# Combine weights turned into rows inside the last tile, and two second-layer matrices with homes of their own that load at the last down product

**Profile.** How to read it: one execution, slowest core, us unless ns; L and a number is a source line. 1 busy time by engine, 2 the same in 40 slices (tenths; PEclk the granted TensorE clock), 3 DMA queues, 4 the chain that set the end, 5 groups by cost and what they waited for, 6 DMA issues and landing times.

```text
span 671.1 us, 12604 instructions
## 1 busy us (share of the span) xinstructions
PE 612.7 (91%) x4799; PEld 553.9 (83%) x4799; DVE 413.2 (62%) x816; ACT 375.6 (56%) x830; POOL 210.6 (31%) x179
## 2 busy tenths in 40 slices
PE   2935997999999999999999999999999999987984
PEld 2725997999999998999999999998999999975263
DVE  8787775575767676766766676857675443343122
ACT  1645663566756575575657575747575757752021
POOL 5151652333333333243333333333333223331000
PEclk9977996999999999999999999999999999998798
DMA  9970030403030404040404040403000029975238
GB/s 299 334 226 4 7 125 1 131 23 109 9 122 2 131 1 130 1 130 1 130 2 131 1 130 1 130 1 116 15 15 5 11 81 400 398 257 190 93 114 267
DMA packets 43125, 71.75 MB, mean 107 GB/s; under 512 B 4144, under 2 KB 29744, under 8 KB 43056
## 3 DMA queue, kind: packets, MB, share of 16 engines
q1 hardware_dynamic: 43056, 70.84, 31.8%
HBM read 61.39 MB, written 4.72 MB: 99 GB/s over the span
## 4 chain that ended last, share of the span: by engine, by line
PE 81%; DVE 7%; ACT 4%; DMA 3%; issue 2%; POOL 1%; SPq 0%; DVEq 0%; POOLq 0%; ACTq 0%
PE hb L1077 29%; PE yb L1092 27%; PE ab L947 3%; PE ab L923 3%; PE ab L917 3%; PE ab L935 3%; DVE zs L1313 2%; DMA over_att<-w_dram 2%; PE ab L959 2%; PE yb L1211 1%; PE hb L1238 1%; PE pb L1102 1%; PE ab L887 1%; DMA rT<-r_by_channel_dram 1%; PE pb L1111 1%
## 5 line engine op out<-in xcount | busy, mean ns | idle before, releaser
L626 POOL TENSOR_TENSOR g_lo<-ang,g_hi 128x384 fp32r<-128x384 f32 x128 | 133.1, 1040 | 359.9 <-ACT g_hi L759 359.9
L1077 PE MATMUL hb<-x_hi,win 128*128 128x384 f32 x768 | 228.4, 351 | 16.1 <-DVE x_lo L1521 12.9
L1092 PE MATMUL yb<-wout,g_hi 128*128 128x384 f32 x768 | 197.8, 338 | 0.0
L1077 PEld LDWEIGHTS hb<-x_hi,win 128*128 128x128 f32 x768 | 143.0, 191 | 27.0 <-DVE x_lo L1521 13.3
L754 ACT ACTIVATE ang<-hb 128x384 int32<-128x384 f32 x128 | 62.7, 490 | 154.1 <-PE hb L1077 153.7
L1528 DVE SCALAR_TENSOR_TENSOR ang<-ang,hb 128x384 f32<-128x384 int32 x128 | 70.7, 553 | 121.8 <-ACT ang L754 121.7
L1092 PEld LDWEIGHTS yb<-wout,g_hi 128*128 128x128 f32 x768 | 139.3, 190 | 0.3
L1077 PE MATMUL hb<-x_lo,win 128*128 128x384 f32 x384 | 130.2, 339 | 0.0
L1092 PE MATMUL yb<-wout,g_lo 128*128 128x384 f32 x384 | 129.4, 337 | 0.0
L1536 DVE SCALAR_TENSOR_TENSOR ang<-ang,hb 128x384 f32<-128x384 f32 x128 | 70.1, 548 | 70.6 <-ACT ang L767 70.6
L765 ACT ACTIVATE ang<-ang 128x384 f32<-128x384 f32 x128 | 67.2, 525 | 29.6 <-DVE ang L1528 29.5
(11 more groups left out here) (242 smaller groups left out, 698.1 us busy)
## 6 DMA issues: line engine op xcount, KB each, us to landing
over_att<-w_dram SPq DMA_DIRECT2D x8, 1536.0 KB, 12.7
zs<-zs_dram SPq DMA_DIRECT2D x16, 384.0 KB, 3.2
zp<-zp_dram SPq DMA_DIRECT2D x16, 384.0 KB, 3.9
kT<-k_by_channel_dram SPq DMA_DIRECT2D x16, 384.0 KB, 5.0
rT<-r_by_channel_dram SPq DMA_DIRECT2D x16, 384.0 KB, 6.6
over_win<-w_dram SPq DMA_DIRECT2D x4, 1536.0 KB, 12.9
over_wout<-w_dram SPq DMA_DIRECT2D x4, 1536.0 KB, 8.0
v_tok<-v_by_token_dram SPq DMA_DIRECT2D x16, 288.0 KB, 3.1
```

The source lines that it names most:

```text
L626: g.tensor_tensor(g_lo[(T * NF + f) % RING][:, :], ang[f % 2][:, :], g_hi[(T * NF + f) % RING][:, :].bitcast(F32), ALU.subtract).then_inc( ...
L1077: last = t.matmul(hb[f % 2][:, 0:TT], win[:, f, w, k, :], x[:, k, :], start=(n == 0), stop=(n == 3 * DK - 1))
L1092: last = t.matmul(yb[c][:, 0:DM], gx[(T * NF + f) % RING][:, c * P:(c + 1) * P], wout[:, f, w, :], start=(f == 0 and n == 0), stop=(f == N ...
```

**Old kernel.**

- time, median of 3 runs: 672.28 us (672.05 to 675.18)
- the profiled execution: its own time / its span: 672.84 us / 671.1 us
- PE busy: 612.7 us (91%)
- DVE busy: 413.2 us (62%)
- ACT busy: 375.6 us (56%)
- POOL busy: 210.6 us (31%)
- granted TensorE clock, whole span: 0.966
- granted clock, 602.0 to 612.3 us: 0.83
- granted clock, 619 to 623 us: 0.50
- granted clock, 623 to 631.6 us: 0.65
- granted clock, 631.6 to 649 us: 1.00

**Computes.**

```python
def _moe_ref(x, w_in, w_out):                 # x: 3072 x 384
    h = x @ w_in
    g = h * np.cos(h)
    return g @ w_out

def _moe2_ref(x, phi, w1, w2):                # phi 384x32, w1 8x384x1024, w2 8x1024x384
    logits = x @ phi
    d = np.exp(logits - logits.max(0, keepdims=True))
    d /= d.sum(0, keepdims=True) + 1e-09
    slot_input = (d.T @ x).reshape(E, S_per_e, D)
    for e in range(E):
        h = np.maximum(slot_input[e] @ w1[e], 0.0)
        slot_out[e] = h @ w2[e]
    c = np.exp(logits - logits.max(1, keepdims=True))
    c /= c.sum(1, keepdims=True) + 1e-09
    return c @ slot_out.reshape(n_slots, D)
```

**Patch.** The division is moved into slot 13 of the last tile on VectorE (behind that slot's gate), the five transposes into slot 14 on TensorE (behind its down product), and the copies of their result into the start of slot 15 on ScalarE; the rows now overwrite the combine weights themselves (`cT` is a view of `c_all`). The two second-layer matrices get homes of their own (`home_a`, `home_b`): the first is loaded after the last down product, right behind the matrix that was already loaded there, and the second once the last tile's logits and sums are through (`add_full`, `cexp_done`). Small buffers of the end (`h1`, `h1T`, `pick`, `so_rep`, `so4`) take the homes of the first-layer matrices instead, so the first ReLU and the clearing of `pick` wait for both halves of the first half of the experts.

```diff
--- before.py
+++ after.py
@@ -119,6 +119,7 @@
 POST_SLOT = 2
 
 HALF = DM // 2
+ROWS_SLOT = NF - 2
 PAIRS_OUT = NT * CH // 8
 EARLY_CT = (NT - 1) * CH // 4
 
@@ -194,6 +195,8 @@
         alpha = sb("alpha", [CS, 1])
         tile_max = sb("tile_max", [CS, 1])
         tile_sum = sb("tile_sum", [CS, 1])
+        csum = sb("csum", [P, (NT - 1) * CH])
+        crcp = sb("crcp", [P, (NT - 1) * CH])
 
 
 
@@ -224,12 +227,11 @@
         ctok = sb("ctok", [P, CH, NS], where=body)
         dtok = sb("dtok", [P, CH, NS], where=body)
         cmax = sb("cmax", [P, CH], where=body)
-        csum = sb("csum", [P, (NT - 1) * CH], where=body)
-        crcp = sb("crcp", [P, (NT - 1) * CH], where=body)
-
-
-        BEFORE_ATTENTION = 3 * DK * TT + 2 * TT + 2 * RING * TT + CH * DM + P + 2 * CH * NS + 8 + 2 * 24
-        TAIL = NT * CH // 4 * P + 4 * DM + DK * E * 32 + (2 + CH) * NS + 3 * 8 + P + 4 * EF + 8 * E * SPE
+
+
+        LAYERS = 2 * DK * TT + 2 * TT + 2 * RING * TT
+        BEFORE_ATTENTION = LAYERS + DK * EF
+        SMALL = DK * E * 32 + DM + (2 + CH) * NS + 3 * 8 + P
 
         u_cols = sb("u_cols", [P, QUADS, PAIRS, 2], where=body)
         mask = sb("mask", [P, P], where=body)
@@ -266,11 +268,9 @@
         over_win = [sb(f"over_win{j}", [P, DK * EF], where=tail) for j in range(NSTAGE)]
         over_wout = [sb(f"over_wout{j}", [P, DK * EF], where=tail) for j in range(NSTAGE)]
 
-        cT = sb("cT", [P, NT * CH // 4, P], where=tail)
-        so_rep = sb("so_rep", [P, DM], where=tail)
+        home_a = sb("home_a", [P, DK * EF], where=tail)
         siT = sb("siT", [P, DK, E, 32], where=tail)
         si = sb("si", [NS, DM], where=tail)
-        so4 = sb("so4", [P, 2, DM], where=tail)
         merge = sb("merge", [CS, NS], where=tail)
         max_row = sb("max_row", [1, CH, NS], where=tail)
         max_slot = sb("max_slot", [1, NS], where=tail)
@@ -278,17 +278,26 @@
         neg_all = sb("neg_all", [CS, 1], where=tail)
         alpha_all = sb("alpha_all", [CS, 1], where=tail)
         lE = sb("lE", [CS, P], where=tail)
-        pick = sb("pick", [P, 2, 4, E, SPE], where=tail)
-        h1 = sb("h1", [P, 2, EF], where=tail)
-        h1T = sb("h1T", [P, 2, EF // P, P], where=tail)
-        sb("over_post", [P, BEFORE_ATTENTION - TAIL], where=tail)
+        sb("over_layers", [P, LAYERS - DK * EF - SMALL], where=tail)
+        home_b = sb("home_b", [P, DK * EF], where=tail)
         over_att = [sb(f"over_att{j}", [P, DK * EF], where=tail) for j in range(6)]
         tail.close()
+
+
+        late = ExitStack()
+        sb("under_late", [P, 2 * NSTAGE * DK * EF + BEFORE_ATTENTION], where=late)
+        so_rep = sb("so_rep", [P, DM], where=late)
+        so4 = sb("so4", [P, 2, DM], where=late)
+        pick = sb("pick", [P, 2, 4, E, SPE], where=late)
+        h1 = sb("h1", [P, 2, EF], where=late)
+        h1T = sb("h1T", [P, 2, EF // P, P], where=late)
+        late.close()
+        cT = c_all[:, :, :].rearrange("p (m c) n -> p m (c n)", c=4)
 
         HOMES = over_att[:4] + [over_win[0], over_wout[0], over_win[1], over_wout[1],
                             over_win[2], over_wout[2], over_win[3], over_wout[3]]
         w1 = [[HOMES[4 * g + j][:, :].rearrange("p (k n) -> p k n", n=EF) for j in range(4)] for g in range(2)]
-        w2_homes = [HOMES[8:], over_att[4:] + over_att[:2]]
+        w2_homes = [HOMES[8:], over_att[4:] + [home_a, home_b]]
         w2 = [[w2_homes[g][j][:, :].rearrange("p (f n) -> p f n", n=DM) for j in range(4)] for g in range(2)]
 
         ob = [HOMES[4 + n][:, :].rearrange("p (a c n) -> p a c n", a=2, n=DM) for n in range(PAIRS_OUT)]
@@ -556,9 +565,10 @@
                 sp.wait_ge(y_step, (NT - 1) * NF + per * (n + 1))
                 load(1 - n // 2, 2 * (n % 2) + 1)
 
-            sp.wait_ge(h_exp_full, 2)
-            for j in range(2, 4):
-                load_w2(1, j)
+            load_w2(1, 2)
+            sp.wait_ge(add_full, 1)
+            sp.wait_ge(cexp_done, 1)
+            load_w2(1, 3)
             for half in range(2):
                 cols = slice(half * HALF, (half + 1) * HALF)
                 for n in range(PAIRS_OUT):
@@ -646,6 +656,7 @@
 
             pool.wait_ge(y_step, NT * NF)
             g.memset(siT[:, :, :, :], 0.0).then_inc(cleared, 1)
+            pool.wait_ge(h_exp_full, 2)
             g.memset(pick[:, :, :, :, :], 0.0).then_inc(picked, 1)
             pool.wait_ge(picked, 1)
 
@@ -791,10 +802,18 @@
                 act.wait_ge(w_in[i], 16 * (NF // NSTAGE) if i < NSTAGE else 16)
                 a.copy(weights_part(i, HI), weights_part(i, LO, True)).then_inc(w_hi, 1)
 
+            def early_rows():
+                act.wait_ge(ct_full, 1)
+                a.copy(cT[:, 0:4, :], ab[0][:, :].rearrange("p (m n) -> p m n", n=P)).then_inc(ct_read, 1)
+                act.wait_ge(ct_full, 2)
+                a.copy(cT[:, 4:EARLY_CT, :], ab[1][:, 0:(EARLY_CT - 4) * P].rearrange("p (m n) -> p m n", n=P)).then_inc(ct_read, 1)
+
             def tile_steps(mid, late):
                 for slot in range(SLOTS):
                     if late is not None and slot == LAG - 1:
                         mlp_out(late)
+                    if mid == NT - 1 and slot == ROWS_SLOT + 1:
+                        early_rows()
                     for T, q, step in quads_at(mid, slot):
                         attention_out(T, q, step)
                     mlp(mid, slot)
@@ -823,11 +842,6 @@
 
 
             high(NT - 1, NF - 1)
-            act.wait_ge(ct_full, 1)
-            a.copy(cT[:, 0:4, :], ab[0][:, :].rearrange("p (m n) -> p m n", n=P)).then_inc(ct_read, 1)
-            act.wait_ge(ct_full, 2)
-            a.copy(cT[:, 4:EARLY_CT, :], ab[1][:, 0:(EARLY_CT - 4) * P].rearrange("p (m n) -> p m n", n=P)).then_inc(ct_read, 1)
-
             act.wait_ge(y_step, NT * NF)
             act.wait_ge(pb_full, (NT - 1) * POST_USES)
             for c in (0, 2):
@@ -1123,6 +1137,20 @@
                         last = t.matmul(pb[NS * c:NS * (c + 1), 0:DM], dtok[:, c, :], x2[:, c, :], start=True, stop=True)
                     last.then_inc(pb_full, 1)
 
+            def chunks_to_rows(m, bank, at):
+                return t.transpose(bank[:, at * P:(at + 1) * P], c_all[:, 4 * m:4 * m + 4, :].rearrange("p c n -> p (c n)"), ident[:, :])
+
+            def early_rows():
+                for b in range(2):
+                    wait(pe, ab_read[b], NT - 1, uses_per_tile(b), 0)
+                pe.wait_ge(c_ready, 1)
+                for m in range(4):
+                    last = chunks_to_rows(m, ab[0], m)
+                last.then_inc(ct_full, 1)
+                for m in range(4, EARLY_CT):
+                    last = chunks_to_rows(m, ab[1], m - 4)
+                last.then_inc(ct_full, 1)
+
             def tile_steps(mid, late):
                 for slot in range(SLOTS):
                     if slot < LAG and late is not None:
@@ -1132,6 +1160,8 @@
                     mlp_down(mid, slot - LAG)
                     for T, q, step in quads_at(mid, slot):
                         attention(T, q, step)
+                    if mid == NT - 1 and slot == ROWS_SLOT:
+                        early_rows()
                     if late is not None:
                         post(late, slot - POST_SLOT)
 
@@ -1144,16 +1174,6 @@
                 tile_steps(T, T - 1 if T else None)
 
 
-            def chunks_to_rows(m, bank, at):
-                return t.transpose(bank[:, at * P:(at + 1) * P], c_all[:, 4 * m:4 * m + 4, :].rearrange("p c n -> p (c n)"), ident[:, :])
-
-            pe.wait_ge(c_ready, 1)
-            for m in range(4):
-                last = chunks_to_rows(m, ab[0], m)
-            last.then_inc(ct_full, 1)
-            for m in range(4, EARLY_CT):
-                last = chunks_to_rows(m, ab[1], m - 4)
-            last.then_inc(ct_full, 1)
             for f in range(NF - LAG, NF):
                 mlp_down(NT - 1, f)
 
@@ -1565,6 +1585,18 @@
                     wait(dve, post_done, T, 1, 0)
                     v.tensor_scalar(slot_sum, slot_sum, alpha[:, 0:1], tile_sum[:, 0:1], ALU.mult, ALU.add).then_inc(post_done, 1)
 
+            def divide(chunks, chain_, done):
+
+                n = chunks.stop - chunks.start
+                v.tensor_reduce(csum[:, 0:n], c_all[:, chunks, :], X, ALU.add).then_inc(chain_, 1)
+                dve.wait_ge(chain_, 1)
+                v.tensor_scalar(crcp[:, 0:n], csum[:, 0:n], 1e-9, None, ALU.add).then_inc(chain_, 1)
+                dve.wait_ge(chain_, 2)
+                v.reciprocal(csum[:, 0:n], crcp[:, 0:n]).then_inc(chain_, 1)
+                dve.wait_ge(chain_, 3)
+                v.tensor_tensor(c_all[:, chunks, :], c_all[:, chunks, :],
+                                csum[:, 0:n].rearrange("p (c a) -> p c a", a=1).broadcast_to([P, n, NS]), ALU.mult).then_inc(done, 1)
+
             def tile_steps(mid, late):
                 own_post = [0]
                 for slot in range(SLOTS):
@@ -1578,6 +1610,9 @@
                     gate(mid, slot)
```

(20 more changed lines are left out.)

**Outcome.** The edit saved 0.71% of the run time.

The changed kernel takes 668.68 us (median of five runs, 667.07 to 668.70) against 672.28 us before: 3.6 us less by the medians, and a ratio of 0.9929 with a 95% interval of 0.9905 to 0.9953, which is 3.2 to 6.4 us with 4.8 us in the middle. The profiled execution took 667.07 us (span 665.4 us), against 672.84 us (671.1 us) before. Both are one execution each; four of the five runs after lie 1.5 to 1.6 us above the profiled one, so the two traces differ by more than the medians do.

What follows compares the result with a forecast made beforehand. The prediction took the division, transposes and slower clock behind TensorE's last slot to lie on the path. Gains of 3.4 + 1.1 = 4.5 us gave 667.8 us, range 665.8 to 669.8.

Steps and rivals of the forecast that it cites:

- The early loads: Second-layer expert matrices, loaded some 15 us earlier, cost nothing; of 11.72 us on the chain only TensorE's real 1.1 us returns.
- The block behind the last slot: Division, transposes and slower clock before the last three down products leave the path; tile end 612.3 to about 608.9, 3.4 us gained.
- The price inside the tile: Division delays the next two gates about 2.9 us; TensorE waits some 1.3 us in slot 14; last low part ends near 607.0.
- the later ReLU: First expert layer: the ReLU, now later, was said to have slack; no cost was given for it.
- The fear of the clock: Slot 14's wait halves TensorE's clock; five stretches take 3.12 instead of 1.56 us, 7.8 us lost, 675.6 us; slower by over 0.5%: 0.03.
- The stores: Stores at the kernel's end: said to shift as a whole, with no gain or loss of their own.
- The two terms of the sum: 3.4 us from the end of the last tile and 1.1 us from the early second-layer loads, together 4.5 us.

**Why the prediction was right.**

**Main cause.** The kernel became faster mainly because the division of the combine weights and their five transposes no longer stand between the last slot of the last tile and the three down products behind it. Before, TensorE idled 4.17 us there; with division and transposes moved into the tile and the two matrices still loaded late, the last down product ended 3.6 us earlier and the kernel took 669.13 us against 672.67 us before, 3.5 us less. The early loads give the smaller part: with them alone the kernel took 671.31 us, 1.4 us less than before.

**The block behind the last slot: 3.4 us were forecast, 3.81 us came.** The prediction saw that the idle time, the transposes and the slower clock behind them were all on the path, and that the same division would delay the two last gates. From before to after the idle time of TensorE went from 4.17 to 1.30 + 0.16 us (2.7 us), the transposes from 1.33 to 0.74 us (0.6 us, since they now run at full clock), and the 27 matmuls of the three down products from 5.59 to 3.12 + 1.87 = 4.99 us (0.6 us). Together this is 3.9 us, against 3.81 us measured at the copy of the last down product.

**The price inside the tile.** In each slot VectorE works on a gate, whose low part GpSimd finishes and TensorE's down product needs; the division now stands behind the gate of slot 13, ahead of the last two. The prediction put the wait of TensorE in slot 14 at 1.3 us; it was 1.30 us. It put the end of the last low part at 607.0 us; it was 606.59 us, and this 0.4 us is all the difference between 3.4 and 3.81. With the division left out the last down product came 1.56 us earlier, so a division that takes 3.1 us on an engine that is 62% busy costs half of its length. With the transposes and ScalarE's copies put behind the last slot and the division left in the tile, TensorE's 1.3 us of waiting vanished and the tile ended only 0.5 us earlier: the gates set the end, not the wait.

**The early loads: 1.1 us were forecast, 1.4 us came.** The chain of waits charged 11.72 us to the two matrices, and the prediction took only the 1.1 us in which TensorE had nothing else to do. The first 192 matmuls of the second layer went from 9.32 us to 7.94 us. The term was 0.3 us too small because it counted only the idle time between the matmuls: run in two parts they also take longer (2.78 us for 64 alone and 5.41 us for 128, against 7.94 us for 192 in one go). With the loads put back late in the changed kernel, the chain gave them 11.99 us and the waits 1.4 us, and the stretch up to the end of those matmuls grew by 1.6 us. The prediction also said that the later ReLU has slack; the first layer took 16.64 instead of 16.48 us.

**The fear of the clock.** The way to a slower kernel was that TensorE's new wait would drop its clock to half for the five stretches behind it, 7.8 us. It did not: behind 1.30 us of idling the granted clock was 1.00 from 599.5 to 608.5 us, while behind 4.17 us it had been 0.51 for 3.2 us. The Trainium skill, "TensorE: Matmul & The Clock Gate", The HAM clock gate, says that the clock goes to half after idling and comes back after sustained work. The trace agrees behind the gap of 4.17 us; the gap of 1.30 us shows that not every idle time is followed by a fall.

**The stores.** They were forecast to shift as a whole. The last copy of the output shifted by 5.13 us and the end of the span by 5.7 us; the tail of stores was 7.3 us instead of 7.9. In the four experiments it was 7.3 to 8.0 us whatever was edited, so this is not put down to the change.

**The total.** 4.5 us were forecast, and 5.1 us came up to the last copy in the two traces. The medians differ by 3.6 us, and 667.8 us was forecast for 668.68 us measured. Four of the five runs lie about 1.6 us above the profiled one, at a mean granted clock of 0.962 to 0.964 where that had 0.970. Where in them the clock was lower was not traced, so that part stays open. The two terms of the sum came out 0.4 and 0.3 us above their forecasts in the traces, while the gain by the medians is 0.9 us below its forecast. So that the total came this near is in part luck; the mechanism rests on the stages of the traces and not on it.

**What to carry to other kernels.**

Price a transfer on the chain of waits by the time the waiting engine really stood still behind it, not by its length in the chain: here 11.7 us on the chain were worth 1.4 us, while taking 4.2 us of idling elsewhere off the path, with the transposes and the slower clock behind it, was worth 3.8 us, almost three times as much. When side work is moved from behind a loop into it, add what it does to the loop's last pass: here the engine had idle time enough, but the work stood ahead of a gate in program order and gave back half of its own length. Both terms can be estimated from the timeline before the change is built.

**What the runs showed of the hardware.**

VectorE's division beside GpSimd. The multiplication of the weights (128x672, both inputs in SBUF) took 0.86 us with GpSimd idle and 1.68 us when GpSimd had begun an operation 0.04 us before it (1.68 and 1.70 us in the two experiments that left the division in the tile); the 128x21 addition took 0.18 us alone and 0.85 us when GpSimd was at work. In the kernel before the two fall like this (timeline):

```profile
603.10 0.99 POOL L626 TENSOR_TENSOR g_lo<-ang,g_hi 128x384 fp32r<-128x384 f32 x1 [1.43 <-ACT g_hi L759]
603.28 0.85 DVE L1603 TENSOR_SCALAR crcp<-csum 128x21 f32<-128x21 f32 x1
...
604.49 0.86 DVE L1607 TENSOR_TENSOR c_all<-c_all,csum 128x672 f32<-128x672 f32 x1
```

The addition ends at 604.13 us, 0.04 us behind GpSimd's operation. GpSimd's own operation kept its 1.0 us in each case. The Trainium skill, "SBUF — State Buffer", Who interferes with whom, says that a VectorE operation with two SBUF inputs, or in a mode that uses both ports, and a GpSimd operation that reads SBUF block each other, and whichever starts first keeps the port to its end. The trace agrees for the multiplication, which has two such inputs: it started second and finished behind GpSimd. The addition did the same, but whether it ran in such a mode no trace shows. In each of its two places the division met GpSimd once, and the whole of it took 2.95 us before and 3.10 us in the tile; so the 2.95 us that the prediction carried over were nearly right. No run here moved the division away from GpSimd's operations, so what this cost the total was not measured.

TensorE's clock in the first expert layer. The first 48 matmuls of that layer took 8.24 us in the changed kernel and 6.68 us with the loads late, with the same instructions. In both TensorE came from a stretch with many short waits at half clock; in the first the half clock lasted until 5.8 us into the layer, in the second until 2.6 us. These are the changed kernel's stretches:

```profile
616.20:619.40 3.20, 1.81 (x5) 0.39 (x3) 1.80 (x8) 0.51 (x2) 0.00 (x0) 0.50 1.09 357
619.40:624.90 5.50, 5.44 (x28) 1.38 (x32) 0.00 (x0) 0.01 (x1) 0.00 (x0) 0.50 0.70 250
624.90:633.20 8.30, 8.30 (x74) 2.10 (x66) 1.38 (x2) 0.77 (x2) 1.37 (x3) 0.98 0.01 2
```

Half of the 3.2 us between them is the 1.6 us by which the two traces differ. The kernel before took 8.20 us for these matmuls and the one with the loads alone early 7.92 us; the one with transposes and copies moved back behind the last slot took 6.81 us and the one without the division 6.83 us. Early or late loads do not sort these times, and what does was not tested. The spread is as large as the smaller part of this change: effects of 1 to 2 us here are read from a stage of the trace, not from one total.
